# The decay of a linear-attention state in interleaved units: one table multiplication on VectorE, or four scaled copies on ScalarE

## What was changed

In the woven units the decay is taken from VectorE's order (carry_unit) and put into ScalarE's (own), ahead of the eviction of the preceding unit's y. ScalarE's function fade, four scaled copies, is the one that the units alone use. The table wfade, its tile and its semaphore go; the tile spare is enlarged by as much as wfade held. The additions of the update stay on VectorE, and the semaphores between the operations stay the same.

```diff
--- before.py
+++ after.py
@@ -79,8 +79,8 @@
     ALU = mybir.AluOpType
     ACT = mybir.ActivationFunctionType
 
-    kr, kv, wu, powers, wsq, wtok, wfade, mask = (
-        t[k] for k in ("kr", "kv", "wu", "powers", "wsq", "wtok", "wfade", "mask"))
+    kr, kv, wu, powers, wsq, wtok, mask = (
+        t[k] for k in ("kr", "kv", "wu", "powers", "wsq", "wtok", "mask"))
     wrev, wpow = (powers[:, :, a, :] for a in range(2))
     lev, r_state, k_state, state, faded, blocks, y = (
         t[k] for k in ("lev", "r_state", "k_state", "state", "faded", "blocks", "y"))
@@ -114,7 +114,6 @@
     table = sem("table")
     zeroed = sem("zeroed")
     zeroed_too = sem("zeroed_too")
-    wfade_ready = sem("wfade_ready")
     spread = sem("spread")
     table_moved = sem("table_moved")
     wtok_ready = sem("wtok_ready")
@@ -416,12 +415,6 @@
                 last = dve.copy_predicated(out, free(mask[:, :], at, [(0, 2), (0, HP), (1, W)]), products)
             last.then_inc(placed, 1)
 
-        def fade(n, k, x, ready, done):
-
-            dve.wait_ge(ready, n + 1)
-            dve.tensor_tensor(faded[:, x, :], state[:, k, x, 0:HP * D],
-                              wfade[:, :, :].rearrange("p h d -> p (h d)"), ALU.mult).then_inc(done, 1)
-
         def carry_to_middle(n, k, home):
 
             dve.wait_ge(faded_early, n + 1)
@@ -529,10 +522,7 @@
             if not final(b):
                 n, _, k = unit_of(b, i)
                 carry_to_middle(n, k, home_of(b, i))
-                fade(n, k, 1, middle_ready, faded_late)
                 carry_on(n, k, i, home_of(b, i))
-                if has_next(b, i):
-                    fade(n + 1, 1 - k, 0, start_ready, faded_early)
 
         def next_of(b, i):
             return *unit_of(b, i + 1), in_sbuf
@@ -614,8 +604,6 @@
             if final(b):
                 low_x2(b, 1)
 
-        dve.wait_ge(wfade_ready, 1)
-        fade(NC, NC % 2, 0, start_ready, faded_early)
         low_x(0, 0)
         for b in range(B):
             batch(b)
@@ -732,7 +720,6 @@
         copy(r_state[:, :, :].rearrange("p h (x t) -> p h x t", x=2),
              wrev.unsqueeze(2).to_broadcast([PD, HP, 2, W])).then_inc(spread, 1)
         copy(psum[0:PD, TABLE, :], powers[:, :, :, :].rearrange("p h a w -> p (h a w)")).then_inc(table_moved, 1)
-        copy(wfade[:, :, :], wsq[:, 6, :].unsqueeze(2).to_broadcast([PD, HP, D])).then_inc(wfade_ready, 1)
         act.wait_ge(turned, 1)
         copy(wtok[:, :], psum[:, YB, 0:HP * PD]).then_inc(wtok_ready, 1)
         act.wait_ge(zeroed_too, 1)
@@ -842,6 +829,10 @@
         def own(b, i):
 
             n, pair, k = unit_of(b, i)
+            if not final(b):
+                fade(n, k, 1, middle_ready, faded_late)
+                if has_next(b, i):
+                    fade(n + 1, 1 - k, 0, start_ready, faded_early)
             if not begun(b, i):
                 evict_y(n - 1, pair - 1 + i % 2, 1 - k)
 
@@ -934,6 +925,7 @@
                     high_x2(b, 0)
             high_x2(b, 1)
 
+        fade(NC, NC % 2, 0, start_ready, faded_early)
         split_x(0, 0)
         act.wait_ge(fn_loaded, START)
         act.activation(fn[:, 1:2], fn[:, 0:1], ACT.Sqrt)
@@ -1508,14 +1500,14 @@
             tiles(early, {
                 "kr": ([PD, 2, 2, HP, C], fp32), "kv": ([C, 2, HP * PD + DM], fp32), "wu": ([PD, HP, 2], fp32),
                 "powers": ([PD, HP, 2, W], fp32), "wsq": ([PD, 7, HP], fp32),
-                "wtok": ([C, HP * PD], fp32), "wfade": ([PD, HP, D], fp32),
+                "wtok": ([C, HP * PD], fp32),
                 "mask": ([C, MASKS], mybir.dt.int32), "lev": ([PD, len(SCALED), HP, C], fp32),
                 "r_state": ([PD, HP, C], fp32), "k_state": ([C, HP * PD], fp32),
                 "state": ([PD, 2, 2, HP * D + 64 - D], fp32), "faded": ([PD, 2, HP * D], fp32),
                 "blocks": ([C, 2, 2, HP, W], fp32), "y": ([PD, 2, HP, C], fp32)})
         with ExitStack() as early:
             tiles(early, {"w2_high": ([128, OFF2[-1]], f32r), "w2_raw": ([128, OFF2[-1]], fp32)})
-        tiles(ctx, {"w2": ([128, 2, OFF2[-1]], f32r), "spare": ([128, 64], fp32),
+        tiles(ctx, {"w2": ([128, 2, OFF2[-1]], f32r), "spare": ([128, 256], fp32),
                     "convw": ([128, QF, 3], fp32)})
         with ExitStack() as early:
             tiles(early, {"w1_high": ([128, OFF1[-1]], f32r), "w1_raw": ([128, OFF1[-1]], fp32)})
```

## The program it belongs to

```python
def _attn_ref(r, k, v, w, u):          # B, H, S, D = 4, 8, 768, 48
    state = np.zeros((B, H, D, D))
    for t in range(S):
        kt, vt, rt = (k[:, :, t], v[:, :, t], r[:, :, t])
        cur = np.einsum('bhd,bhe->bhde', u[None] * kt, vt)
        y[:, :, t] = np.einsum('bhd,bhde->bhe', rt, state + cur)
        state = w[None, :, :, None] * state + np.einsum('bhd,bhe->bhde', kt, vt)
    return y

def _moe_ref(x, w_in, w_spatial, b_spatial, w_out):    # first network, d_ff = 1024
    h = np.maximum(x @ w_in, 0.0)
    u, v = (h[..., :d_ff // 2], h[..., d_ff // 2:])
    v_n = (v - mean(v)) / np.sqrt(var(v) + 1e-06)
    v_s = np.einsum('ts,bsd->btd', w_spatial, v_n) + b_spatial[None, :, None]
    return (u * v_s) @ w_out

def reference(...):
    x = _attn_ref(...)                  # as B, S, H * D
    x = _moe_ref(x, ...)
    return _moe2_ref(x, ...)            # second network: product, convolution over time, gate, product
```

## The kernel as it stood

| | before |
|---|---|
| time, median of 3 runs | 679.39 us (675.22 to 680.75) |
| profiled execution, its own time and span | 681.03 us, 679.2 us |
| PE busy / DVE / ACT / POOL, whole span | 642.2 / 442.2 / 284.3 / 236.6 us |
| units alone, 0 to 80 us: PE / DVE / ACT busy | 63.59 / 50.16 / 32.19 us |
| 180 to 280 us, of the woven units: PE / DVE / ACT busy | 96.44 / 68.43 / 28.42 us |
| granted TensorE clock, whole span; 180 to 280 us | 0.947; 0.98 |

### Profiler output for the unedited kernel

One profiled execution on the slowest core, in us unless ns is written; L12 is line 12 of the kernel. 1 busy time (PEld: TensorE's weight loads), 2 busy tenths in 40 slices (PEclk: granted clock), 3 DMA queues, 4 the chain that ended last, 5 costly groups with the idle time before them and its releaser, 6 DMA issues. The chain is left out here.

```text
span 679.2 us, 21990 instructions
## 1 busy us (share of the span) xinstructions
PE 642.2 (95%) x9456; PEld 602.5 (89%) x9456; DVE 442.2 (65%) x782; ACT 284.3 (42%) x619; POOL 236.6 (35%) x198
## 2 busy tenths in 40 slices
PE   4889898999999899999899999998999999999998
PEld 4788777899987799987799989898999999999997
DVE  5756675666768656768756644323887777877874
ACT  3343434112235212224411315434755755665665
POOL 3546405221214323113422202465335434433433
PEclk9655597999999899999999999999999999999999
DMA  7455511224322423432133310600505105100101
GB/s 243 141 151 179 140 60 48 63 75 154 99 83 57 136 67 100 137 101 66 51 114 89 125 27 31 240 16 1 140 1 138 72 1 139 71 1 1 71 0 70
DMA packets 34999, 59.44 MB, mean 88 GB/s; under 512 B 2912, under 2 KB 27616, under 8 KB 34912
## 3 DMA queue, kind: packets, MB, share of 16 engines
q1 hardware_dynamic: 30208, 51.11, 24.0%
q0 software_dynamic: 4704, 7.08, 4.1%
HBM read 41.66 MB, written 16.52 MB: 86 GB/s over the span
## 5 line engine op out<-in xcount | busy, mean ns | idle before, releaser
L64 PE MATMUL psum<-w,vn 128*128 128x384 f32 x576 | 112.8, 346 | 5.9 <-DVE work L513 5.7
L1485 POOL TENSOR_TENSOR gated<-work,gated 128x383 fp32r<-128x383 f32 x64 | 77.1, 1224 | 117.9 <-ACT gated L1404 117.9
L64 PEld LDWEIGHTS psum<-w,vn 128*128 128x128 f32 x576 | 101.2, 192 | 8.6 <-DVE work L513 6.1
L412 DVE COPY_PREDICATED blocks<-mask,psum 128x256 f32<-128x256 int32 x96 | 49.1, 512 | 90.8 <-ACT blocks L727 47.8
L64 PE MATMUL acc<-w,gated 128*128 128x384 f32 x576 | 106.1, 338 | 0.4 <-POOL gated L1485 0.4
L64 PEld LDWEIGHTS acc<-w,gated 128*128 128x128 f32 x576 | 101.3, 188 | 0.8 <-POOL gated L1485 0.8
L966 PEld LDWEIGHTS psum<-lev 48*64 48x64 f32 x3840 | 75.4, 153 | 20.0 <-issue 18.9
L966 PE MATMUL psum<-lev 48*64 48x32 f32 x3840 | 82.4, 236 | 10.5 <-issue 5.1
L727 ACT ACTIVATE gated<-work 128x384 fp32r<-128x384 f32 x32 | 16.8, 524 | 134.0 <-DVE work L517 132.1
L1454 DVE SCALAR_TENSOR_TENSOR work<-hidden,convw,work 128x383 f32<-128x383 f32 x64 | 62.8, 982 | 3.2 <-ACT work L1387 3.0
L1461 DVE TENSOR_TENSOR work<-hidden,gate 128x383 f32<-128x383 f32 x64 | 35.7, 558 | 40.2 <-ACT gate L1396 39.8
(11 more groups left out here) (86 smaller groups left out, 996.9 us busy)
## 6 DMA issues: line engine op xcount, KB each, us to landing
kr<-in_kr SPq DMA_DIRECT2D x24, 448.0 KB, 4.0
kv<-in_kv SPq DMA_DIRECT2D x24, 416.0 KB, 3.8
w_raw<-in_w SPq DMA_DIRECT2D x10, 768.0 KB, 6.8
first_out<-x2s SPq DMA_DIRECT2D x18, 384.0 KB, 3.9
attention_out<-y SPq DMA_DIRECT2D x48, 96.0 KB, 2.2
x_in<-attention_out SPq DMA_DIRECT2D x8, 576.0 KB, 4.4
x_other<-first_out POOLq DMA_DIRECT2D x4, 1152.0 KB, 8.1
out_dram<-out SPq DMA_DIRECT2D x24, 192.0 KB, 2.0
```

Of the source, the lines that this page charges most:

```text
L64: last = pe.matmul(out, left(a, k), right(c, k), start=(first and k == ks[0] and n == 0), stop=(final and k == ks[-1] and n == 2))
L412: last = dve.copy_predicated(free(out, g, [(HP * W, 2), (2 * g, HP * W // (2 * g)), (1, g)]), free(mask[:, :], at, [(0, 2), (g, HP * W // ...
L1485: pool.tensor_tensor(gated[:, g % 2, 1, lo:hi], work[:, g % 2, lo:hi], gated[:, g % 2, 0, lo:hi].bitcast(fp32), ALU.subtract).then_inc(g_l ...
```

## Expected

TensorE was taken as the bound in the three interleaved batches; losses of about 5.3 us a batch, 16 in three, less 2.3 and 2, gave 12 us slower: 691 us, range 682 to 701.

## Measured

Run time went up by 2.2%.

| | before | after |
|---|---|---|
| time, median of 6 runs | 678.87 us (675.22 to 680.75) | 689.84 us (687.22 to 690.86) |
| ratio to before | | 1.0218, 95% interval 1.0172 to 1.0264 |
| span of the profiled execution | 679.2 us | 688.3 us |
| two woven batches (below) | 214.59 us | 223.87 us |

The kernel became slower by 11.0 us in the medians (1.6%). The ratio counts the undisturbed executions alone and is not the quotient of the two medians, here and in the experiments. The two traces are of executions with nearly the same mean granted clock, 0.947 and 0.948, and their spans differ by 9.1 us.

A forecast was written before the change was run, and what follows sets the result against it.

The forecast's parts named there:

- TensorE is the bound: In the three interleaved batches TensorE is nearly always busy, waits about 14 us in all; its gain or loss decides.
- VectorE's relief brings nothing by itself: VectorE loses 36 multiplications of 0.71 us, but its own time is not on the path.
- The rival: VectorE, relieved of 25.6 us, ends both waits of 8.0 us, ScalarE's delays find slack: 671 us; chance 0.07 (faster by over 1%).
- the state comes 1.0 us late in the fourth and the sixth unit: Decay between the state additions delays the coarse products: 1.0 us in the fourth unit, about the same in the sixth.
- 4 x 0.322 = 1.29 us: One decay on ScalarE, four operations, takes 1.29 us instead of a median 0.71 on VectorE (0.36 undisturbed).
- the first unit loses 1.3 us: First unit: the relu freeing TensorE's bank, behind two decays, an addition and the eviction, ends 1.3 us late.
- the second unit loses an estimated 2 us: Second unit: the delay runs through relus, statistics, root and normalisation to the spatial products, an estimated 2 us.
- The 4.3 us taken off the sum: Deducted from 16 us in three batches: 2.3 for the wait that exists already, 2 for losses that overlap.
- all three woven batches lose alike: Each of the three interleaved batches was counted as losing about 5.3 us, 16 in three.
- the two consequences: Two ways to reach TensorE: decay between the state additions; both decays ahead of y's eviction and the relu on ScalarE.

## Looking back

### Why the prediction was right

The prediction was 691 us in a range of 682 to 701, for a kernel slower by over 1%; measured were 689.84 us and a ratio of 1.0218 (1.0172 to 1.0264).

The main cause of the outcome: decays that TensorE's next work waits for were made longer and put into the middle of ScalarE's order. One decay took 1.01 us in four operations on ScalarE, with a hand-over from VectorE and back, against 0.36 us undisturbed on VectorE without one. By the traces two of the three woven batches took 223.9 us instead of 214.6: 5.4 us of that are longer idle time of TensorE, 3.9 us longer busy time for the same products, with its clock at half in two stretches instead of one. With the decay that the next unit wants moved behind the unit's first relus on ScalarE, and the decay between the two state additions back on VectorE, they took 213.9 us, with 0.9 us less idle time than before, and the kernel 1.0032 (0.9997 to 1.0067) of the time before, though half of the moved work was still on ScalarE. So it is not ScalarE's added work that costs but what stands behind it.

- That TensorE is the bound and VectorE's relief brings nothing by itself: borne out. VectorE had 17.5 us less to do, and the wait for its bias addition did fall from 5.7 to 1.6 us, but other waits took more. The rival, in which 8.0 us of such waits vanish and ScalarE's delays find slack, gives 671 us and did not come.
- That the state comes 1.0 us late in the fourth and the sixth unit, because the decay stands between the two additions: the mechanism was right, the size 0.8 us (0.77 to 0.86 by the trace). With the decay between the additions alone on ScalarE TensorE's idle time in two batches rose by 4.3 us, and four such waits are 3.2.
- The term mis-sized there is the decay itself: 4 x 0.322 = 1.29 us was added up from single durations, but four operations in a row took 1.01 us, since each starts before the one ahead of it is through. (4 x 0.322 - 1.01) / 3 is 0.09 us of overlap at each. The Trainium skill, on the page "ScalarE: Activation LUTs", section "What ACT_TABLE_LOAD costs", states that back-to-back operations of ScalarE overlap by about 93 ns; the trace agrees, and a sum with it, an estimate, would have had 1.01 us.
- That the first unit loses 1.3 us, because the relu that frees a bank of TensorE stands behind both decays: right in kind, 0.75 and 0.76 us of idle time in the two batches.
- That the second unit loses an estimated 2 us, through relus, statistics, root and normalisation: right in kind. The relus started 4.9 us later and the placement of the coarse products 4.2; TensorE waited 1.51 us for that (1.24 in the third batch) and 0.2 to 0.5 for the normalised v.
- What was left out: the clock, 3 to 4 us of the 9.3 by the traces, and a collision of VectorE with GpSimd over the low parts of x, 1.7 us of waits in two batches.
- The 4.3 us taken off the sum: 2.3 for the wait for the state that existed, 2 for overlap. What fell away was another wait, that for the bias addition, 3.9 us in two batches (4.6 to 0.7); of the wait for the state in the second units 0.5 us went.
- That all three woven batches lose alike: wrong. The second and third lost 4.2 and 5.1 us; the first lost 1.5 us (94.9 against 93.5 us from TensorE's first product of the woven units on), and why it lost so little is open.

That 12 us were forecast and 11.0 measured in the medians (10.7 in the woven units by the traces) is in part luck. For two batches the sum, with what was taken off, comes to two thirds of 11.6, or 7.8 us of waits; TensorE's idle time grew by 5.4, and the clock, which was not in the sum, made up for that and for the first batch.

Parting the change showed the two consequences as separate: in the two batches 3.6 us were lost with only the decay between the additions on ScalarE, 5.8 us with only the other one, 9.3 us with both. The first is all waiting (4.3 us more idle time, and no stretch at half clock). Of the second 1.6 us are idle time and 4.1 us longer busy time, and by the times of the whole kernel it costs no more than the first: 1.0076 (1.0026 to 1.0126) against 1.0112 (1.0062 to 1.0162). With each decay as one operation of 0.455 us (one factor for all four head pairs) 2.7 of the 5.4 us of idle time were left, so about half of the waiting is the length of four operations. That the late eviction of y, and with it a later load, was the cause fell: with the eviction ahead of the decays the collision over x was gone, but the state came later, idle time rose by 9.0 us instead of 5.4, and the kernel still took 1.0206 of the time before.

Two points stay open. With both decays on ScalarE and only the early one moved, the ratio was 1.021 (1.010 to 1.032), which holds both 1.011 and 1.022; the 218.4 us of its trace for the two batches, and the run that lost nothing, are what speak for the reading above. And whether the stretches at half clock follow from the delays is not shown: with the eviction ahead of the decays TensorE waited longest, and its two batches had one such stretch, as before the change.

### What to carry to other kernels

Before work is moved to an engine that is idle half of the time, look at what stands behind it in that engine's order and at which two operations elsewhere it lies between: here 1.0 us between two additions that TensorE waits for cost it 0.8 us a time, and 1.0 us that only the next unit wants cost it idle time ahead of the relus and none some operations later. A result that is wanted only in the next round can be put behind what the bound engine wants now. And a series of short operations is priced by a row that shows the series, not by the sum of single durations.

### What the runs showed of the hardware

A stretch at half clock came in the kernel before behind a single wait of 2.28 us, and after the change behind several shorter ones, the longest 1.51 us. But a wait of 2.33 us one batch later in the kernel before was followed by full clock, and so were waits of 1.06, 0.52, 0.58 and 1.56 us in the second woven batch of the run with each decay in one operation. So the delays of the second unit may be paid a second time through the clock, 3 to 4 us here; that they must be is not shown.

The late load and the delayed operations also met on new neighbours. In the second woven batch the three subtractions that make the low part of x took 3.26 us instead of 1.50 undisturbed (1.99 at this place before) while GpSimd multiplied k, and TensorE waited 0.98 us for them, in the third batch 0.68:

```profile
201.44 3.26 DVE L461 TENSOR_TENSOR xT<-x_in,xT 128x384 fp32r<-128x384 f32 x3 [1.10 <-ACT xT L715]
201.62 1.38 POOL L622 TENSOR_TENSOR k_state<-kv,wtok 128x448 f32<-128x448 f32 x1 [12.81 <-DMA kv<-in_kv]
...
204.75 2.34 PE L64 MATMUL psum<-w,xT 128*128 128x512 f32 x9 [0.98 <-DVE xT L461]
```

The Trainium skill, on the page "SBUF — State Buffer", section "SBUF: two separate sides", says that VectorE and GpSimd share a pair of ports by an exclusive lock, which an operation of VectorE with two inputs in SBUF takes against one of GpSimd that reads there. These rows agree in kind, and so does the decay on VectorE, which took 0.36 us undisturbed and up to 1.35 us while GpSimd made the low part of the normalised v, in the kernel before:

```profile
209.15 4.35 POOL L662 TENSOR_TENSOR vn<-v,vn 128x512 fp32r<-128x512 f32 x3 [7.32 <-ACT vn L727]
...
211.02 1.35 DVE L422 TENSOR_TENSOR faded<-state,wfade 112x192 f32<-112x192 f32 x1
```
